# Block product with the plain weight block second, last operands split from their slots, the logarithm one half group behind

### Which function is being tuned?

```python
# B, H, S, D = 4, 8, 576, 64; 2304 tokens, d_model 512, d_ff 2048
k_p = k.reshape(B, H, S // 8, 8, D).mean(axis=3)
v_p = v.reshape(B, H, S // 8, 8, D).mean(axis=3)
attn = softmax(matmul(q, k_p.T) / sqrt(D))
x = matmul(attn, v_p)                       # to 2304 x 512
h = x @ w_in                                # layer 0
g = where(h >= 1, h, where(h <= -1, 0, (h + 1) ** 2 / 4))
x = g @ w_out
h = x @ moe2_w_in                           # layer 1
g = maximum(h, 0) + log1p(exp(-abs(h)))
out = g @ moe2_w_out
```

### Which lines change?

Three things. First, products 1 and 2 change places: G12 with the plain block b21 is second, S2 with its weight sum third; the loads of the raw weight blocks move one quad earlier and in another order (b21 first), and the results are added up in another order, which takes nine accumulations on VectorE for each group of tokens where there were eight. Second, the last piece of the last G11 operand isn't read back from DRAM: ScalarE and VectorE split it straight from the two slots where it was made, and the loads into these two slots wait for that. Third, in layer 1 ScalarE does the logarithm of a half group after Abs and Exp of the next one, and the logarithm of the last one after the loop. VectorE's order in layer 1 stays as it was, and its total() of a half group waits for that logarithm.

```diff
...
 W_TURNS = ((), (0, 1), (2, 3, 4), (5,))
 OUT_BUFS = 4
-G11, S2, G12, S3, S1, S4, G22, G21 = range(8)
+G11, G12, S2, S3, S1, S4, G22, G21 = range(8)
 G_PAIR = ((G11, G21), (G12, G22))
-FINAL_OF = {2: (0, 0), 4: (1, 1), 5: (0, 1), 6: (1, 0)}
-Y_OPS = (((0, 0, None),), ((0, 1, (0, 0)),), ((0, 0, (0, 0)),), ((1, 0, (0, 1)),),
+FINAL_OF = {1: (0, 0), 4: (1, 1), 5: (0, 1), 6: (1, 0)}
+Y_OPS = (((0, 0, None), (0, 1, None)), ((0, 0, (0, 0)),), ((0, 1, (0, 1)),), ((1, 0, (0, 1)),),
          ((1, 1, (1, 0)), (0, 1, (0, 1))), ((0, 1, (0, 1)),), ((1, 0, (1, 0)),))
-Y_BEFORE = (0, 3, 6, 9, 12, 18, 21, 24)
+Y_LAYER = NT * sum(len(ops) for ops in Y_OPS)
 BANKS_OF = (1, 3, 2, 0)
...
             return layer * LAYER_FILLS + k
+        def firsts_until(layer, i, piece):
+
+            return layer * (NT if piece < PIECES - 1 else NT - 1) + i + 1
+
         def stores_until(u):
             slot = u % SLOTS
...
         turn_number = {m: t for t, m in enumerate(v_of_turn)}
-        def x_piece(n, piece):
+        LAST_FIRST = NT + NT - 1
+
+        def x_parts(n, piece):
             layer, k = divmod(n, LAYER_FILLS)
+            at = piece * PIECE
+            if k == LAST_FIRST and piece == PIECES - 1:
+                slots = [use_of(layer, q) % SLOTS for q in (QUADS - 2, QUADS - 1)]
+                return [(slice(at + h * TB, at + (h + 1) * TB), ops[:, slot, G11, :]) for h, slot in enumerate(slots)]
             if k < 2 * NT:
-                return X[:, piece, TT * (k % NT):TT * (k % NT + 1)]
+                return [(slice(at, at + PIECE), X[:, piece, TT * (k % NT):TT * (k % NT + 1)])]
             u = use_of(layer, QUADS + k - 2 * NT)
-            return ops[:, u % SLOTS, 2 * piece:2 * piece + 2, :].rearrange("p j t -> p (j t)")
+            return [(slice(at, at + PIECE), ops[:, u % SLOTS, 2 * piece:2 * piece + 2, :].rearrange("p j t -> p (j t)"))]
         b11 = w_raw[:, :, :, :].rearrange("p a f (j d) -> p (a f j) d", d=DH)
         def t_source(p):
-            return (b11, t_raw[:, 3, :, :], t_raw[:, 2, :, :], t_raw[:, 3, :, :], t_raw[:, 3, :, :],
-                    t_raw[:, 1, :, :], t_raw[:, 3, :, :])[p]
+            return (b11, t_raw[:, 0, :, :], t_raw[:, 3, :, :], t_raw[:, 3, :, :], t_raw[:, 3, :, :],
+                    t_raw[:, 2, :, :], t_raw[:, 3, :, :])[p]
         def t_ready(eng, layer, p):
             if p == 0:
                 eng.wait_ge(b11_loaded, 16 * (layer + 1))
-            elif p == 2:
-                eng.wait_ge(raw_loaded[2], 16 * (layer + 1))
+            elif p == 1:
+                eng.wait_ge(raw_loaded[0], 16 * (layer + 1))
             else:
-                eng.wait_ge(t_added, 6 * layer + (0, 2, 2, 3, 4, 4, 6)[p])
+                eng.wait_ge(t_added, 6 * layer + (0, 0, 2, 3, 4, 4, 6)[p])
         def banks_free(v):
...
             def load_raw(layer, r):
-                k, n = ((0, 1), (1, 1), (1, 0))[r]
+                k, n = ((1, 0), (0, 1), (1, 1))[r]
                 sp.wait_ge(*quad_done(layer, 4 + r))
                 sp.dma_start(t_raw[:, r, :, :], wout_src[layer][k][:, :, n * DH:(n + 1) * DH]
                              ).then_inc(raw_loaded[r], 16)
...
                 u, (p, i) = use_of(layer, QUADS + m - NT), divmod(m, NT)
                 sp.wait_ge(*slot_free(u))
+                if m - NT in (SLOTS - 2, SLOTS - 1):
+                    sp.wait_ge(*fill_done(fill_of(layer, LAST_FIRST), PIECES - 1))
                 sp.dma_start(ops[:, u % SLOTS, :, :], gops[layer][p, i, :, :, :]).then_inc(ops_loaded[u % SLOTS], 16)
             def load_first(layer, i, piece):
...
                         load_first(layer, k // JJ, (k % JJ) // 2 - 1)
                     if k >= JJ and k % JJ == 0:
                         load_first(layer, k // JJ - 1, PIECES - 1)
-                    if k >= QUADS - 2:
-                        load_raw(layer, k - QUADS + 2)
-                load_first(layer, NT - 1, PIECES - 1)
+                    if k >= QUADS - 3:
+                        load_raw(layer, k - QUADS + 3)
                 for m in range(NT, STEPS):
                     load_ops(layer, m)
-                    if m == NT:
-                        load_raw(layer, 2)
                     if layer == 0 and m >= STEPS - 2:
                         load_weights(1, m - STEPS + 2)
                 for k in range(2, JJ):
...
             def t_sums(layer, p):
-                b12, b22, b21, t = (t_raw[:, r, :, :] for r in range(4))
+                b21, b12, b22, t = (t_raw[:, r, :, :] for r in range(4))
                 n = 6 * layer
-                if p == 1:
+                if p == 2:
                     pool.wait_ge(b11_loaded, 16 * (layer + 1))
-                    pool.wait_ge(raw_loaded[0], 16 * (layer + 1))
                     pool.wait_ge(raw_loaded[1], 16 * (layer + 1))
+                    pool.wait_ge(raw_loaded[2], 16 * (layer + 1))
                     pool.wait_ge(*quad_done(layer, 7))
                     nc.gpsimd.tensor_tensor(t, b12, b11[:, :, :], ALU.subtract).then_inc(t_added, 1)
                     pool.wait_ge(t_added, n + 1)
                     nc.gpsimd.tensor_tensor(t, b22, t, ALU.subtract).then_inc(t_added, 1)
                 elif p == 3:
-                    pool.wait_ge(t_lo, 2 * (layer * PRODUCTS + 1 + 1))
+                    pool.wait_ge(t_lo, 2 * (layer * PRODUCTS + 2 + 1))
                     nc.gpsimd.tensor_tensor(t, b22, b12, ALU.subtract).then_inc(t_added, 1)
                 elif p == 4:
                     pool.wait_ge(t_lo, 2 * (layer * PRODUCTS + 3 + 1))
                     nc.gpsimd.tensor_tensor(t, b12, b11[:, :, :], ALU.subtract).then_inc(t_added, 1)
                 elif p == 6:
                     pool.wait_ge(t_lo, 2 * (layer * PRODUCTS + 4 + 1))
-                    pool.wait_ge(raw_loaded[2], 16 * (layer + 1))
+                    pool.wait_ge(raw_loaded[0], 16 * (layer + 1))
                     nc.gpsimd.tensor_tensor(t, b22, t, ALU.subtract).then_inc(t_added, 1)
                     pool.wait_ge(t_added, n + 5)
                     nc.gpsimd.tensor_tensor(t, b21, t, ALU.subtract).then_inc(t_added, 1)
...
                     s_sums(layer, k)
                     if layer == 1 and W_LATE <= k + 3 < JJ:
                         lo_w(1, k + 3)
-                for p in (1, 3, 4, 6):
+                for p in (2, 3, 4, 6):
                     t_sums(layer, p)
...
                 if k >= 2 * NT:
                     u = use_of(layer, QUADS + k - 2 * NT)
                     act.wait_ge(ops_loaded[u % SLOTS], 16 * loads_until(u))
+                elif k == LAST_FIRST and piece == PIECES - 1:
+                    act.wait_ge(g_made, layer * HPAIRS + HPAIRS - 1)
                 elif k >= NT:
-                    act.wait_ge(first_loaded[piece], 16 * (layer * NT + k - NT + 1))
+                    act.wait_ge(first_loaded[piece], 16 * firsts_until(layer, k - NT, piece))
                 elif layer == 1:
                     act.wait_ge(y_added, y_count(0, STEPS - NT + k))
-                data = slice(piece * PIECE, (piece + 1) * PIECE)
-                nc.scalar.activation(xs[n % 2][:, 0, data], x_piece(n, piece), ACT.Copy).then_inc(fill_hi, 1)
+                for data, source in x_parts(n, piece):
+                    last = nc.scalar.activation(xs[n % 2][:, 0, data], source, ACT.Copy)
+                last.then_inc(fill_hi, 1)
             def hi_w(layer, k):
...
                 nc.scalar.activation(t, bank_pair(v_of_pair[n]), ACT.Abs).then_inc(h_abs, 1)
                 act.wait_ge(h_abs, a + 1)
                 nc.scalar.activation(t, t, ACT.Exp, scale=-1.0).then_inc(u_made, 1)
+
+            def plus_one(a):
+
                 act.wait_ge(u_made, a + 1)
-                act.wait_ge(g_made, n - 1)
-                nc.scalar.activation(t_b[:, a % 2, :, :], t, ACT.Copy, bias=1.0).then_inc(b_made, 1)
+                nc.scalar.activation(t_b[:, a % 2, :, :], t_a[:, a % 2, :, :], ACT.Copy, bias=1.0).then_inc(b_made, 1)
             def log(a):
...
                             square(a)
                         else:
                             exp_abs(a)
-                            log(a)
+                            if a > 0:
+                                log(a - 1)
+                            plus_one(a)
                     if layer == 0 and k + 3 < JJ:
                         hi_w(0, k + 3)
                     if k % JJ < PIECES and k // JJ + 1 < NT:
...
                     if k >= QUADS - 2:
                         for piece in range(2 * (k - QUADS + 2), 2 * (k - QUADS + 2) + 2):
                             fill_hi_piece(fill_of(layer, NT), piece)
+                if layer == 1:
+                    log(HPAIRS - 1)
                 for m in range(1, STEPS + 2):
                     if m < STEPS:
                         for piece in range(PIECES):
...
             def fill_lo_piece(n, piece):
-                data = slice(piece * PIECE, (piece + 1) * PIECE)
                 dve.wait_ge(fill_hi, PIECES * n + piece + 1)
```

(12 more changed lines are left out.)

### Where does the old version spend its time?

How to read it: one execution, slowest core, us unless ns; L and a number is a source line. 1 busy time by engine, 2 the same in 40 slices (tenths; PEclk the granted TensorE clock), 3 DMA queues, 4 the chain that set the end, 5 groups by cost and what they waited for, 6 DMA issues and landing times.

```text
span 943.0 us, 12913 instructions
## 1 busy us (share of the span) xinstructions
PE 863.6 (92%) x4986; PEld 838.0 (89%) x4986; DVE 631.7 (67%) x662; ACT 460.2 (49%) x665; POOL 392.0 (42%) x297
## 2 busy tenths in 40 slices
PE   7887899999999949999999979989997659999998
PEld 7665799999999939999999979888986659999997
DVE  4999466444446566679666777787777957668652
ACT  3877443232123333444446766776776633444442
POOL 6998156575444460130001674655454560103000
PEclk8998899999999969999999999999999789999999
DMA  8972146666555766455613345463544685555631
GB/s 193 209 193 75 31 150 194 227 215 203 193 196 198 243 260 251 147 194 201 246 44 91 136 145 179 146 225 134 189 156 154 204 318 201 201 206 183 231 118 67
DMA packets 106425, 168.56 MB, mean 179 GB/s; under 512 B 21888, under 2 KB 94080, under 8 KB 101760
## 3 DMA queue, kind: packets, MB, share of 16 engines
q1 hardware_dynamic: 101568, 163.07, 51.9%
q10 hardware_dynamic: 4800, 4.72, 1.5%
HBM read 96.99 MB, written 70.78 MB: 178 GB/s over the span
## 4 chain that ended last, share of the span: by engine, by line
PE 62%; ACT 14%; DVE 13%; issue 4%; POOL 3%; DMA 3%; SPq 0%; ACTq 0%; POOLq 0%; DVEq 0%
PE ps L1045 32%; PE ps L1027 24%; DVE t_a L871 6%; ACT t_a L644 3%; ACT t_b L647 3%; ACT t_a L642 3%; PE ps L971 2%; DVE ops L884 2%; DMA t_raw<-in_moe_w_out_dram 2%; ACT qT L560 2%; PE ps L998 1%; DVE xs L829 1%; DVE t_a L874 1%; POOL t_raw L516 1%; ACT xs L616 1%
## 5 line engine op out<-in xcount | busy, mean ns | idle before, releaser
L1027 PE MATMUL ps<-xs,W 128*128 128x384 f32 x2304 | 412.2, 339 | 15.7 <-DVE t_a L874 10.1
L1027 PEld LDWEIGHTS ps<-xs,W 128*128 128x128 f32 x2304 | 404.1, 190 | 24.4 <-issue 18.6
L1045 PE MATMUL ps<-xs,Tm 128*128 128x384 f32 x2016 | 362.0, 340 | 36.1 <-DVE xs L829 36.1
L1045 PEld LDWEIGHTS ps<-xs,Tm 128*128 128x128 f32 x2016 | 356.9, 192 | 38.2 <-issue 28.6
L616 ACT ACTIVATE xs<-ops 128x768 fp32r<-128x768 f32 x144 | 109.6, 834 | 161.3 <-PE ps L1045 161.3
L494 POOL TENSOR_TENSOR ops<-ops 128x384 f32<-128x384 f32 x48 | 51.5, 1073 | 291.9 <-DVE ops L884 185.7
L829 DVE TENSOR_TENSOR xs<-ops,xs 128x768 fp32r<-128x768 f32 x144 | 152.0, 1116 | 0.0
L634 ACT ACTIVATE t_a<-t_a 128x768 f32<-128x768 f32 x48 | 40.8, 850 | 138.5 <-DVE t_a L853 138.5
L897 DVE TENSOR_TENSOR X<-ps,X 128x768 f32<-128x768 f32 x42 | 39.6, 955 | 98.3 <-PE ps L1045 98.3
L853 DVE TENSOR_SCALAR t_a<-ps 128x768 f32<-128x768 f32 x48 | 45.9, 956 | 86.7 <-PE ps L1027 86.4
L871 DVE SCALAR_TENSOR_TENSOR t_a<-t_b,t_a 128x768 f32<-128x768 f32 x48 | 62.1, 1293 | 51.6 <-ACT t_b L647 51.6
(11 more groups left out here) (57 smaller groups left out, 725.4 us busy)
## 6 DMA issues: line engine op xcount, KB each, us to landing
gops<-ops SPq DMA_DIRECT2D x48, 1344.0 KB, 5.8
ops<-gops SPq DMA_DIRECT2D x36, 1536.0 KB, 6.8
X<-gops SPq DMA_DIRECT2D x24, 384.0 KB, 6.4
w_raw<-in_moe_w_in_dram SPq DMA_DIRECT2D x32, 256.0 KB, 3.7
t_raw<-in_moe_w_out_dram SPq DMA_DIRECT2D x6, 1024.0 KB, 9.4
k_raw<-in_k_dram SPq DMA_DIRECT2D x16, 288.0 KB
q_raw<-in_q_dram SPq DMA_DIRECT2D x32, 144.0 KB, 5.0
v_raw<-in_v_dram SPq DMA_DIRECT2D x16, 288.0 KB
```

What stands on the lines that cost most here:

```text
L1027: last = mm(banks[:, tb, :], W[:, slot, f, part, c * P:(c + 1) * P], x[:, x_part, at:at + TB], start=c == 0 and s == 0, stop=c == KC - 1 a ...
L1045: last = mm(banks[:, d, :], Tm[:, t, part, j, d * P:(d + 1) * P], g[:, g_part, at * TB:(at + 1) * TB], start=at == 0 and s == 0, stop=at = ...
```

### How fast was the old version?

| what | value |
| --- | --- |
| median of 3 runs | 949.44 us |
| profiled execution's own time | 944.8 us |
| its span | 943.0 us |
| mean granted TensorE clock | 0.962 |
| TensorE matmul busy | 863.6 us (92%) |
| VectorE busy | 631.7 us (67%) |
| ScalarE busy | 460.2 us (49%) |
| GpSimd busy | 392.0 us (42%) |
| TensorE waits in the products for the low part of an operand (L829) | 36.1 us, 6 times |
| TensorE waits in stage one for a free bank (L874) | 10.1 us, 12 times |
| TensorE waits in stage one for a weight block from GpSimd (L487) | 5.2 us, 2 times |

### Faster or slower?

The kernel now needs 5.5% less time.

The changed kernel takes 896.01 us (median of 4 runs, 891.38 to 899.97) against 948.04 us of the kernel before in the same comparison: ratio 0.9452, 95% interval 0.9393 to 0.951. The profiled execution took 899.97 us with a span of 898.2 us, 44.8 us less than the span before.

What follows compares the result with a forecast made beforehand. TensorE was taken as the bound except in three stretches held up by serial work elsewhere. From 949.4 us, 18 for layer 1's stage one and 13 and 19 for the turns gave 899; predicted 900 us, range 888 to 918.

Steps and rivals of the forecast that it cites:

- Stage one of layer 1: Layer 1's stage one: 26 us lost to ScalarE's chain, 4.7 us a half group against 4.2; 16 to 20 back.
- The loop that returns: Layer 1's stage one, logarithm behind: Abs, Exp, Ln and L884 take 4.0 us a half group, just under TensorE.
- The turns: Turn into the products: serial store, read back and weight sum; 13 us back in layer 0, 19 in layer 1.
- the two terms: The gains expected at the turns into the products: 13 us in layer 0 and 19 in layer 1.
- left over: At the turns: VectorE's backlog after layer 1's last half groups and the first loaded operand behind the last store remain.
- three steps to hide in: In the products: the weight sum for S2 is hidden behind three steps; no separate size given.
- The slower side: Layer 1's stage one: total() waits for the late logarithm, 5.9 us a half group, 57 us, about 956; slower 0.03.
- The ninth accumulation: VectorE in the products: the added accumulation falls where VectorE has slack; no separate size given.

Runs made afterwards that it cites:

- two further edits: On the changed kernel: product 1's first operand loaded early, 890.07 us; layer 1's first product operand split at quads 16 to 19, 896.91 us; both, 883.87 us.

### Why was the prediction right?

The kernel was forecast at 900 us (888 to 918) and took 896 us, against 948 us of the kernel before beside it. The main cause of the gain: in three stretches, stage one of layer 1 and the turn into the products of each layer, TensorE lost 26, 15 and 27 us while it waited for serial work of other engines and of the DMA, and the change shortened just that work. By the traces 45.4 us of these came back.

That 896 lies so near 900 is in part luck. Stage one gave 3 us more than forecast and the two turns 8 us less. And the medians differ by 52 us where the two profiled executions differ by 44.8: the one before (944.8 us) was faster than every timed run of that comparison, the one after (899.97 us) the slowest of its four, and the untouched attention varies by several us.

**Stage one of layer 1** was said to be bound by ScalarE, which did four operations and a wait for VectorE in a row, 4.7 us for a half group against TensorE's 4.2; 16 to 20 us were to come back. The stretch went from 226.3 to 205.2 us. With the delayed logarithm alone the kernel took 920.35 us, 26 us less than before. In that kernel's trace the stretch took 203.6 us. The step was right and a little small, and a shorter backlog also shortened the turn after it, which lost 22.2 instead of 26.7 us with the logarithm alone.

**The loop that returns** was said to be Abs, Exp, Ln and VectorE's total(), 4.0 us, just under TensorE's 4.2. With the same four operations of ScalarE, but plus one ahead of Ln, a half group took 4.52 us and the kernel 910.7 us. So it isn't enough that the logarithm is late; it has to stand ahead of plus one, as the change has it. The margin is small: about 0.4 us a half group, read from how long before the next Abs total() ends.

**The turns** were said to be serial: last store, read back of the last piece, weight sum. 13 and 19 us were to come back, and 9.8 and 14.4 did, 3 and 5 us less. The mechanism was right in the main, but the three don't stand in one row. The chain that ended last in layer 0's turn of the kernel before:

```profile
321.39 8.80 DMA t_raw<-in_moe_w_out_dram
...
330.41 4.54 POOL t_raw L514
...
335.01 5.17 POOL t_raw L516
...
341.37 2.36 DVE Tm L838 x2
343.73 0.87 DVE X L894
344.60 4.56 DVE xs L829
```

It is the load of b22, which the queue issues behind the last store, then the two sums for the weight block, 9.7 us, then VectorE: the weight block's low part (L838), the copy of a result (L894) and the operand's low part (L829). The read back isn't on it; it ran beside it, as a second branch. Taken alone the direct split brought nothing (945.9 against 946.7 us) and the product order 9 us; together they brought 23 us, and with the logarithm in place, taking out the split cost 15 us. TensorE waits for the later of two branches, and each edit shortens one. The forecast took both together and so didn't have to tell them apart.

**What the two terms lacked** is in the statement that the first loaded operand stays "left over" behind the last store, and that the weight sum for S2 "has three steps to hide in". The chain that ended last in layer 0 of the changed kernel:

```profile
323.77 12.31 DMA ops<-gops
...
336.17 0.85 ACT xs L627
...
337.04 6.21 DVE xs L847 x2
```

Behind the last store and the load of b22 the operand took 12.31 us to land (7.2 us is the median of such loads), and then the split of its first two pieces took 6.21 us instead of 1.8. The sum for S2 was in time for product 2, but it ran at that moment and held VectorE up. TensorE waited 2.68 us for the first of these pieces and 2.80 for the second. With this load alone issued ahead of the last store, the kernel took 890 us (an interval that overlaps with the changed kernel's) and by the trace layer 0's 21 product steps ran without a pause: the pieces were then split from 333.10 to 336.64 us, and the sum began only at 336.54. The late load and the collision went together; neither was taken away alone.

**The slower side** was that a late logarithm drags sums, stores and weight blocks along, up to 5.9 us a half group. It didn't come: 4.16 us. The two waits for weight blocks fell from 5.2 to 3.1 us. The ninth accumulation, a second copy of product 0's result of 0.95 us, was said to fall where VectorE has slack. In the changed kernel's turns no copy is on the chain that ended last; in the kernel with the new order alone the two copies were, with 1.73 us.

**Was the exchange of the products needed?** With the old order kept, and the raw blocks only loaded a quad earlier, the kernel took 901.3 us, 6 us above the changed one, with overlapping intervals; by the traces its turns lost 22.9 us and those of the changed kernel 17.9. So the exchange mainly takes b22's load (8.8 us, behind the last store) and the sum behind it off the path of product 1, and moving that load earlier does most of the same. The exchange on top of this is worth about 5 us by the traces; whether all of it comes from the time at which GpSimd's sum holds VectorE up wasn't tried apart.

### What carries over to other kernels?

When an engine waits at a join, ask what each branch costs and move them together: here one edit was worth nothing alone and 15 us beside the other, and two further edits gave about 6 and 0 us alone and 12 together (7.7, 0.9 and 11.9 us by the traces). In a software pipeline of in-order engines, write down the loop that returns (which operation waits for which across two iterations); the order of two operations of equal length inside it decided about 15 us. And a transfer that needs nothing new is worth issuing ahead of the last store in its queue, even if its reader comes only three steps later: here that took away both pauses of a turn.

### What did the runs show of the hardware?

A subtraction of VectorE with both inputs in SBUF was held up until GpSimd's running instruction on SBUF had ended. Changed kernel, GpSimd's timeline in layer 0's turn:

```profile
332.62 4.56 POOL L523 TENSOR_TENSOR t_raw<-t_raw,w_raw 128x2048 f32<-128x2048 f32 x1 [9.96 <-DMA t_raw<-in_moe_w_out_dram]
337.26 5.17 POOL L525 TENSOR_TENSOR t_raw<-t_raw 128x2048 f32<-128x2048 f32 x1
```

VectorE's splits by their line, 336 to 350 us (duration ns min/median/max), and over the whole kernel its operations on the function of layer 1 that read one input from PSUM (L893) and both from SBUF (L890):

```profile
L847 DVE TENSOR_TENSOR xs<-ops,xs x8: 945/948/5324, 337.0 to 349.2; 128x768 fp32r<-128x768 f32 x8
L893 DVE SCALAR_TENSOR_TENSOR t_a<-ps,t_a x48: 957/957/960, 500.6 to 708.0; 128x768 f32<-128x768 f32 x48
L890 DVE SCALAR_TENSOR_TENSOR t_a<-t_b,t_a x48: 943/1356/2594, 499.6 to 707.0; 128x768 f32<-128x768 f32 x48
```

The first split began at 337.04 us, in the seam between the two sums, and took 0.95 us. The second ended at 343.25 us, 0.8 us after GpSimd's second sum (337.26 + 5.17 = 342.43): 5.3 us for an operation of 0.95. With an input from PSUM the spread is 3 ns in 48 operations. The Trainium skill, "SBUF — State Buffer", section "Who interferes with whom", says that a VectorE instruction with two SBUF inputs contends with a GpSimd instruction that reads SBUF, and that one with at most one SBUF input, outside certain modes, does not. The trace agrees with both halves. The wait lasts as long as what is left of GpSimd's instruction: beside a 128x384 sum that ran from 651.01 to 652.62 us, the subtraction of L890 begun at 651.67 took 1.76 us, against 5.3 beside the 128x2048 one. It goes the other way too: a 128x384 sum begun at 655.63, 0.16 us behind a subtraction of 0.95 us, took 1.66 us, and the next one 1.01.

The granted clock fell behind some of TensorE's waits in the turns, and not by their length alone. The 12 matmuls behind the 4.11 us wait of the kernel before took 4.21 us at a granted clock of 0.50 (1.2 GHz). In the changed kernel the same 12, behind a 2.68 us wait, took 2.35 us at 1.00 (2.4 GHz), but in the first 4 us behind the next wait, of 2.80 us, the clock was 0.57, a mix of the two levels. In the kernel with the new order and the direct split, without the delayed logarithm, it was the other way round: 0.61 behind a wait of 2.30 us and 1.00 behind the next, of 1.62 us. Which wait is followed by slow matmuls isn't explained here; in layer 0's turn the change left one such stretch of two.

The untouched attention varies: the first product step began at 303.75 us in one trace and at 312.46 us in another, while stage one of layer 0 ahead of it ran without a pause in both, from 108.11 and from 116.83 us on. Spans of single executions can't settle a few microseconds for that reason; the lengths of the touched stretches, which agreed to 0.3 us between two executions of the changed kernel, can.
